# A second MLP whose tile loops are written out on every engine, with three pairs of accumulator banks and all tiles but the last turned through DRAM

## The chip, the cores and the metric

The kernel runs on one core of one Trainium2 chip. The metric is the device time of one execution in microseconds (us), lower is better. For this kernel a difference of about 0.2% is what a measurement can tell from no change.

The engines of the core are named as in the profile: PE multiplies matrices and writes only to PSUM, the accumulator memory of eight banks; PEld is its weight load; DVE and ACT do elementwise work and reductions; POOL does elementwise work between SBUF tensors; SP issues the DMAs. Each engine runs its own instructions in order, and they wait for each other only through semaphores.

## What is computed

Three stages follow one another: causal attention with a decay (32 heads of 576 rows), a first MLP over 2304 tokens (512 to 2048 to 512), and a second MLP over the same tokens. The change lies wholly in the second:

```python
def _moe2_ref(x, w_in, w_out, g_ln):          # x 2304 x 512, w_in 512 x 1024, w_out 1024 x 512
    h = x @ w_in
    e = np.exp(h - np.max(h, axis=-1, keepdims=True))
    sm = e / (np.sum(e, axis=-1, keepdims=True) + 1e-09)
    solu = h * sm
    mu = np.mean(solu, axis=-1, keepdims=True)
    var = np.mean((solu - mu) ** 2, axis=-1, keepdims=True)
    ln = (solu - mu) / np.sqrt(var + 1e-06) * g_ln
    return (ln @ w_out).astype(np.float32)
```

Every product is made of three passes, since each fp32 operand is split in a rounded high part (`...h`) and a low rest (`...l`): high by high, high by low, low by high.

## The kernel before

The second MLP works on 18 tiles of 128 tokens, numbered t = 0 to 17. One tile goes through these steps:

- ACT `tile_hi` (L651) rounds the tile's columns of `xT` to `x2h`; POOL `split_tile` (L534) makes the low part `x2l`. Both have two buffers, by the tile's parity p.
- PE `hidden2` (L1156) multiplies by the first weights, 24 matmuls of 512 columns into two PSUM banks. `tile_banks(p)` gives banks 2 and 3 to even tiles, 0 and 1 to odd ones.
- DVE `front` (L924): the negated row maximum (L929); ACT `softmax` (L681) exponentiates with a row sum; then DVE adds an epsilon, takes the reciprocal, forms `solu` from the two banks and `e_t` (L935), takes its statistics (L940 to L946) and forms `y_t` (L947), which is not yet divided by the deviation.
- ACT `guess` (L686) computes a first reciprocal root with a logarithm and an exponential; DVE `newton` (L964, three operations on one column, L968 to L973) refines it.
- `y_t` has to be transposed. Tiles 1 to 16 go through DRAM: DVE `turn_blocks` (L950) transposes 32 x 32 blocks into `yq`, and SP `gather` (L439) writes them to a DRAM scratch, waits until they have landed and reads them back in four pieces to `yT`. Tiles 0 and 17 (`on_pe`, L288) are transposed by PE in `turn2` (L1173) into banks 4 and 5.
- ACT `turned_hi` (L693) rounds the transposed tile to `yth`, DVE `turned_lo` (L959) makes `ytl`.
- PE `project2` (L1182): 16 matmuls with `yth`, a wait for `yt_lo`, 8 with `ytl`, into bank 6 or 7. ACT `scale_out` (L703) multiplies by the refined root while it copies to `o_t`, and SP `store` (L434) writes the output.

On PE, DVE, ACT and POOL a function `tile(t, p)` states the order of one round, and `tiles` (L323) runs it: rounds 0, 1, 2 written out, rounds 3 to 14 in a hardware loop of six passes with two rounds each, rounds 15, 16, 17 written out. SP's rounds are written out. The orders of one round are:

- PE: `hidden2(t+1)`, `project2(t-1)`, and `turn2(t)` for the two tiles on PE.
- DVE: `front(t+1)`, `turn_blocks(t+1)`, `turned_lo(t)`, `newton(t+1)`.
- ACT: `tile_hi(t+2)`, `softmax(t+1)`, `scale_out(t-1)`, `turned_hi(t)`, `guess(t+1)`.
- POOL: `split_tile(t+2)`.
- SP: `gather(t)`, `store(t-2)`.

Ahead of the rounds the second weights' rest is split: ACT `weights_hi` rounds eight pieces, POOL makes their low parts `w2outl` (L543 to L546) after `split_tile(0)` and `split_tile(1)`. The first MLP ends in the same stretch: PE runs `hidden2(0)`, then the last `project` (L1119) of the first MLP, and ACT's `store_act` (L656) copies that result out of banks 4 to 7 into `xT`.

The buffers `e_t`, `solu`, `y_t`, `yq`, `yT`, `yth`, `ytl`, `o_t` and the column store `st` have two copies each.

Of the kernel before, what the change touches and what calls it, by code (L numbers as in the profile page):

```python
# [16 lines left out]
ALU = mybir.AluOpType  # L17
# [19 lines left out]
def mlp_attention_kernel(nc, qkT, v, f, w_in, w_out, w2_in, w2_out, g_ln, ident_in, out):  # L37
# [16 lines left out]
    QUADS = P // 32  # L54
    AHEAD = 4
# [9 lines left out]
    with ctx:  # L65
# [98 lines left out]
        st = [place(f"st{p}", [P, 32], F32, c) for p in range(2)]  # L164
# [123 lines left out]
        def on_pe(t):  # L288

            return isinstance(t, int) and t in (0, TILES - 1)  # L290

        def moves(t, p):

            return 8 * QUADS * (t + p)

# [13 lines left out]
        def tile_banks(p):  # L309

            return slice(2 * (1 - p), 2 * (1 - p) + 2)

        assert NF % 4 == 0 and hidden_bank(NF - 4) == tile_banks(0).start and row_bank == hidden_bank(2)

        def early(t, n):

            return isinstance(t, int) and t < n

        def late_tile(t, n):

            return isinstance(t, int) and t >= TILES - n

        def tiles(engine, tile):  # L323

            for t in range(3):
                tile(t, t % 2)
            with engine.Fori(0, (TILES - 6) // 2) as m:
                tile(2 * m + 3, 1)
                tile(2 * m + 4, 0)
            for t in range(TILES - 3, TILES):  # L330
                tile(t, t % 2)

        @block.sync
        def _(sp):
# [103 lines left out]
            def gather(t, p):  # L439

                sp.wait_ge(y_blocks, t)
                sp.dma_start(y_dram[p], yq[p][:].rearrange("r q j c -> r (q j c)")).then_inc(y_out[p], 16)
                sp.wait_ge(y_out[p], 8 * (t + p))
                if not early(t, 3):
# [6 lines left out]
            for t in range(1, TILES - 1):  # L451
                gather(t, t % 2)
                if t >= 2:
                    store(t - 2, t % 2)
            for t in range(TILES - 3, TILES):
                store(t, t % 2)
# [5 lines left out]
        def _(pool):  # L462
# [71 lines left out]
            def split_tile(t, p):  # L534
                pool.wait_ge(t_hi, t + 1)
                if not early(t, 2):
                    pool.wait_ge(h2_ready, t - 1)
                nc.gpsimd.tensor_tensor(x2l[p][:], xT[:, :, bass.ds(t * P, P)], f32(x2h[p][:]), ALU.subtract  # L538
                                        ).then_inc(t_lo, 1)

            for p in range(2):
                split_tile(p, p)
            for n in range(NF2):  # L543
# [4 lines left out]
            def tile(t, p):  # L548
                if not late_tile(t, 2):
                    split_tile(t + 2, p)  # L550

            tiles(pool, tile)
# [3 lines left out]
        def _(act):  # L556
# [94 lines left out]
            def tile_hi(t, p):  # L651
                if not early(t, 2):
                    act.wait_ge(h2_ready, t - 1)
                nc.scalar.activation(x2h[p][:], xT[:, :, bass.ds(t * P, P)], ACT.Copy).then_inc(t_hi, 1)  # L654
# [26 lines left out]
            def softmax(t, p):  # L681
                act.wait_ge(mx_done, t + 1)
                nc.scalar.activation(e_t[p][:].rearrange("p (a b) -> p a b", a=2), bank[:, tile_banks(p), :],
                                     ACT.Exp, bias=st[p][:, 0:1], accum_out=st[p][:, 1:2]).then_inc(e_done, 1)

            def guess(t, p):  # L686

                act.wait_ge(st_step, 6 * t + 6)
                nc.scalar.activation(st[p][:, 7:8], st[p][:, 6:7], ACT.Ln).then_inc(ln_var, 1)
                act.wait_ge(ln_var, t + 1)  # L690
                nc.scalar.activation(st[p][:, 8:9], st[p][:, 7:8], ACT.Exp, scale=-0.5).then_inc(rs_guess, 1)

            def turned_hi(t, p):  # L693
                if on_pe(t):
                    act.wait_ge(y_turned, 1 if t == 0 else 2)
                else:
                    act.wait_ge(y_moved[p], moves(t, p))
                if not early(t, 2):
                    act.wait_ge(o_ready, t - 1)
                nc.scalar.activation(by_token(yth[p]), turned_tile(t, p), ACT.Copy  # L700
                                     ).then_inc(yt_hi, 1)

            def scale_out(t, p):  # L703
                act.wait_ge(o_ready, t + 1)
                act.wait_ge(rs_done, 3 * t + 3)
                if not early(t, 2):
                    act.wait_ge(out_dma[p], t * 8 - 8 * p)
                nc.scalar.activation(o_t[p][:], bank[:, 6 + p, :], ACT.Copy, scale=st[p][:, 11:12]).then_inc(o_scaled, 1)
# [13 lines left out]
            def tile(t, p):  # L722
                if not late_tile(t, 2):
                    tile_hi(t + 2, p)
                if not late_tile(t, 1):
                    softmax(t + 1, 1 - p)
                if not early(t, 1):
                    scale_out(t - 1, 1 - p)
                turned_hi(t, p)
                if not late_tile(t, 1):  # L730
                    guess(t + 1, 1 - p)

            tiles(act, tile)
# [4 lines left out]
        def _(dve):  # L738
# [185 lines left out]
            def front(t, p):  # L924

                stt = st[p]
                h2 = bank[:, tile_banks(p), :]
# [22 lines left out]
            def turn_blocks(t, p):  # L950

                dve.wait_ge(y_done, t + 1)
                if early(t, 2):
                    dve.wait_ge(g_used, NF * CHUNKS)
                elif not early(t, 3):
                    dve.wait_ge(y_moved[p], moves(t - 2, p))
                nc.vector.transpose(yq[p][:].rearrange("p q j c -> p j q c"), y_t[p][:]).then_inc(y_blocks, 1)
# [6 lines left out]
            def newton(t, p):  # L964

                stt = st[p]
# [9 lines left out]
            front(0, 0)  # L976
            newton(0, 0)

            def tile(t, p):
                if not late_tile(t, 1):  # L980
                    front(t + 1, 1 - p)
                    if not late_tile(t, 2):
                        turn_blocks(t + 1, 1 - p)
                turned_lo(t, p)
                if not late_tile(t, 1):
                    newton(t + 1, 1 - p)

            tiles(dve, tile)
# [3 lines left out]
        def _(pe):  # L992
# [163 lines left out]
            def hidden2(t, p):  # L1156
                pe.wait_ge(t_lo, t + 1)
                if early(t, 2):
                    pe.wait_ge(h_act, NF * CHUNKS - 2 * (1 - t))
                else:  # L1160
                    pe.wait_ge(solu_done, t - 1)
                for half in range(2):
                    cols = slice(512 * half, 512 * half + 512)
                    for k in range(KD):
                        if early(t, 1):
                            pe.wait_ge(w2in_lo, 2 * k + half + 1)
                        for x, w in ((x2h[p], w2inh), (x2h[p], w2inl), (x2l[p], w2inh)):
                            last = mm(bank[:, tile_banks(p).start + half, :], x[:, k, :], w[:, k, cols],  # L1168
# [4 lines left out]
            def turn2(t, p):  # L1173
                pe.wait_ge(y_done, t + 1)
                if early(t, 1):
                    pe.wait_ge(x2_act, 2 * CHUNKS + 2)
# [5 lines left out]
            def project2(t, p):  # L1182
                pe.wait_ge(yt_hi, t + 1)
                if not early(t, 2):
                    pe.wait_ge(o_scaled, t - 1)
                for j in range(NF2):
                    if early(t, 1):
# [11 lines left out]
            def tile(t, p):  # L1199
                if not late_tile(t, 1):  # L1200
                    hidden2(t + 1, 1 - p)
                if not early(t, 1):
                    project2(t - 1, 1 - p)
                if on_pe(t):
                    turn2(t, p)

            tiles(pe, tile)
            project2(TILES - 1, 1)

# [30 lines left out]
```

## Time and profile before

| what | us |
|---|---|
| median of three executions (lowest, highest) | 862.05 (861.39, 862.88) |
| the profiled execution | 862.73 |
| its span in the trace | 860.9 |
| PE busy | 828.5 (96%) |
| DVE busy | 554.1 (64%) |
| ACT busy | 385.4 (45%) |
| POOL busy | 265.5 (31%) |

The profile's page has the span in 40 slices, and its busy shares are means over three stages with different limits. The attention stage and the first MLP fill the first 642 us; the second MLP is the stretch from 642.2 us, where its first matmul starts, to the end. It is read by the timelines of the single engines and by the chain of work that ended last in that stretch. The mean granted clock of PE over the span is 0.988 of full speed.

### The profile page before, as it was taken

To read this page: it belongs to the slowest core of one execution; us is meant where nothing else is said; L and a number is where in the kernel's file an instruction comes from. 1 tells how busy PE (TensorE), PEld (TensorE's weight loads), DVE (VectorE), ACT (ScalarE), POOL (GpSimd) and SP (SyncE) were. 2 spreads that over 40 slices of the span, in tenths; PEclk is the share of its full clock that TensorE was granted. 3 is DMA by queue.
4 is the path that set the end of the run, shared out by engine and by line. 5 is a ranking of instruction groups with operands and counts; after the bars stand their busy time and mean duration, and the time that the engine had idled before them with its cause. 6 is when DMAs were issued, how large, how long until landed. Compare 5 with 4: busy or idle time off the path is not lost.

```text
span 860.9 us, 15586 instructions
## 1 busy us (share of the span) xinstructions
PE 828.5 (96%) x4800; PEld 753.2 (87%) x4800; DVE 554.1 (64%) x1226; ACT 385.4 (45%) x870; POOL 265.5 (31%) x272
## 2 busy tenths in 40 slices
PE   3999999999999999999999999999999999999986
PEld 2788888888799999999989999999997888777765
DVE  5788888889888644334334344433457888888882
ACT  3899999999911111111111111111125655555552
POOL 5678778788665100000000000000644111111100
PEclk9899999999989999999999999999999999999998
DMA  6566566655344200000000000000230333333331
GB/s 148 151 158 155 148 148 156 157 154 153 89 123 128 74 26 1 1 1 1 1 3 1 1 1 1 1 1 1 88 99 35 110 121 99 122 122 122 120 107 54
DMA packets 56776, 68.41 MB, mean 79 GB/s; under 512 B 23392, under 2 KB 39904, under 8 KB 56736
## 3 DMA queue, kind: packets, MB, share of 16 engines
q1 hardware_dynamic: 56736, 67.87, 28.4%
q8 instruction: 27, 0.44, 0.2%
q14 instruction: 13, 0.11, 0.0%
HBM read 54.67 MB, written 13.18 MB: 79 GB/s over the span
## 4 chain that ended last, share of the span: by engine, by line
PE 78%; DVE 12%; issue 4%; ACT 2%; DMA 1%; POOL 0%; SPq 0%; DVEq 0%; ACTq 0%; POOLq 0%
PE bank L1116 23%; PE bank L1132 15%; PE bank L1062 8%; PE bank L1136 8%; PE bank L1029 6%; PE bank L1016 4%; PE bank L1012 4%; PE bank L1168 4%; PE bank L1190 3%; DVE solu L935 2%; DVE st L929 2%; DVE y_t L947 2%; PE bank L1193 1%; DVE st L968 1%; DVE ytl L961 1%
## 5 line engine op out<-in xcount | busy, mean ns | idle before, releaser
L649 ACT ACTIVATE slope_h<-bank 128x384 f32<-128x384 f32 x96 | 47.3, 493 | 329.3 <-PE bank L1116 329.3
L892 DVE TENSOR_TENSOR g<-bank,slope_h 128x384 f32<-128x384 f32 x96 | 53.5, 557 | 205.8 <-ACT slope_h L649 205.8
L1116 PE MATMUL bank<-xl,winh 128*128 128x384 f32 x384 | 128.5, 335 | 1.1 <-issue 1.1
L1116 PE MATMUL bank<-xh,winh 128*128 128x384 f32 x384 | 128.7, 335 | 0.6 <-issue 0.6
L1132 PE MATMUL bank<-gh,wouth 128*128 128x384 f32 x384 | 128.4, 334 | 0.2 <-DVE gh L896 0.2
L1116 PE MATMUL bank<-xh,winl 128*128 128x384 f32 x384 | 128.5, 335 | 0.0
L1132 PE MATMUL bank<-gh,woutl 128*128 128x384 f32 x384 | 128.3, 334 | 0.0
L517 POOL TENSOR_SCALAR w2inh<-win_raw 128x512 fp32r<-128x512 f32 x8 | 5.3, 665 | 323.6 <-PE bank L1116 321.4
L575 ACT ACTIVATE sc<-sc,negmax 128x128 f32<-128x128 f32 (+4 forms) x160 | 96.2, 601 | 16.9 <-DVE negmax L784 15.6
L784 DVE CUSTOM_DVE_ANT_0 sc<-bank,dec 128x128 f32<-128x128 f32 (+4 forms) x160 | 86.0, 538 | 21.3 <-PE bank L1029 11.5
L790 DVE TENSOR_TENSOR ptl<-bank,pth 128x128 fp32r<-128x128 f32 (+4 forms) x160 | 76.9, 480 | 9.5 <-ACT pth L584 8.5
L1136 PE MATMUL bank<-gl,wouth 128*128 128x384 f32 x384 | 82.0, 334 | 0.0
L1012 PE MATMUL bank<-k_hh,q_hl 128*128 128x128 f32 (+2 forms) x192 | 67.5, 357 | 12.8 <-DVE q_hl L760 11.3
L1062 PE MATMUL bank<-pth,v_hl 128*128 128x288 f32 (+4 forms) x256 | 78.1, 318 | 1.2
L1029 PE MATMUL bank<-ident,sc 128*128 128x128 f32 (+1 forms) x480 | 74.9, 265 | 3.6 <-DVE ptl L790 2.5
L538 POOL TENSOR_TENSOR x2l<-xT,x2h 128x512 fp32r<-128x512 f32 x18 | 31.2, 1736 | 141.4 <-ACT x2h L654 141.4
L1016 PE MATMUL bank<-k_ll,q_hl 128*128 128x128 f32 (+2 forms) x192 | 74.4, 387 | 0.0
L1116 PEld LDWEIGHTS bank<-xl,winh 128*128 128x128 f32 x384 | 72.2, 188 | 1.4 <-issue 1.4
L1116 PEld LDWEIGHTS bank<-xh,winh 128*128 128x128 f32 x384 | 72.4, 188 | 0.9 <-issue 0.9
L584 ACT ACTIVATE pth<-bank 128x128 fp32r<-128x128 f32 (+4 forms) x160 | 69.2, 433 | 7.9 <-PE bank L1029 6.3
L1132 PEld LDWEIGHTS bank<-gh,wouth 128*128 128x128 f32 x384 | 72.0, 188 | 0.5 <-DVE gh L896 0.5
L1116 PEld LDWEIGHTS bank<-xh,winl 128*128 128x128 f32 x384 | 72.2, 188 | 0.0
(108 smaller groups left out, 1827.7 us busy)
## 6 DMA issues: line engine op xcount, KB each, us to landing
qk_raw<-in_qkT SPq DMA_DIRECT2D x64, 288.0 KB, 4.3
dec<-cum_scratch SPq DMA_DIRECT2D x31, 288.0 KB, 3.3
y_scratch<-yq SPq DMA_DIRECT2D x16, 512.0 KB, 2.7
yT<-y_scratch SPq DMA_DIRECT2D x64, 128.0 KB, 2.8
win_raw<-in_w_in SPq DMA_DIRECT2D x24, 256.0 KB, 3.0
wout_raw<-in_w_out SPq DMA_DIRECT2D x18, 256.0 KB, 2.8
out_x<-o_t SPq DMA_DIRECT2D x18, 256.0 KB, 2.9
v_raw<-in_v SPq DMA_DIRECT2D x32, 128.0 KB, 3.0
```

The source lines that it names most:

```text
L575: nc.scalar.activation(sc[i][:, 0:w], sc[i][:, 0:w], ACT.Exp, bias=negmax[:, k:k + 1], scale=-1.0, accum_out=sums[hh][:, i, 0:1]).then_inc ...
L584: nc.scalar.activation(pt_view(pth[hh], i), turned_view(k, i), ACT.Copy).then_inc(pt_hi, 1)
L784: nc.vector.tensor_tensor_reduce(by_part(sc[i], i), src, by_part(dec[hh], i), -(D ** -0.5), 3e38, ALU.add, ALU.min, negmax[:, k:k + 1]).th ...
L790: nc.vector.tensor_tensor(pt_view(ptl[hh], i), turned_view(k, i), f32(pt_view(pth[hh], i)), ALU.subtract).then_inc(pt_lo, 1)
L892: nc.vector.tensor_tensor(g32[:], bank[:, hidden_bank(n), 0:CH], slope_h[:], ALU.max).then_inc(h_act, 1)
L1012: mm(o, lhs, k_hh[hh][:, c0:c1], start=True, stop=False)
L1016: last = mm(o, lhs, k_ll[hh][:, c0:c1], start=False, stop=True)
L1029: last = nc.tensor.transpose(bank[:, 4 + k % 2, rows * j:rows * j + rows], sc[i][0:rows, P * j:P * j + P], ident[0:rows, 0:rows])
L1062: last = mm(bank[:, 6 + half, a0 - q0:HALF], v_hl[hh][:, j, :], t[hh][:, j, a0:q1], start=(j == 0 and t is pth), stop=(j == last_key and t ...
L1116: last = mm(o, w[:, n, k, :], x[:, k, :], start=(m == 0), stop=(m == len(passes) - 1))
L1132: mm(bank[:, 4 + k, 0:CH], w[:, n, P * k:P * k + P], gh[n % 2][:], start=(n == 0 and w is wouth), stop=False)
L1136: last = mm(bank[:, 4 + k, 0:CH], wouth[:, n, P * k:P * k + P], gl[n % 2][:], start=False, stop=(n == NF - 1))
```

## The change

All five engines' rounds are written out, with no hardware loop. PE runs `hidden2` for tiles 1 and 2 ahead of the rounds, and a round is then `hidden2(t+3)`, `project2(t)`. `tile_banks` rotates over three pairs of banks: 2 and 3, 0 and 1, 4 and 5. Tile 0 goes through DRAM as tiles 1 to 16 do; only tile 17 stays on PE. The column store `st` has six copies. The order of DVE's and ACT's rounds is new, POOL splits tile 2 in the middle of the weights' low parts, and SP's `gather` is cut in `send` and `fetch` with a `store` between them. The core of the diff:

```diff
-        def tile_banks(p):
-            return slice(2 * (1 - p), 2 * (1 - p) + 2)
+        def tile_banks(t):
+            return ((2, 3), (0, 1), (4, 5))[t % LEAD]          # LEAD = 3
...
-            return isinstance(t, int) and t in (0, TILES - 1)  # on_pe
+            return t == TILES - 1
...
+            for t in range(TILES - 1):                         # SP
+                send(t, t % 2)                                 # y_scratch <- yq, waits for y_blocks
+                if t > LEAD:
+                    store(t - LEAD - 1, (t - LEAD - 1) % 2)
+                fetch(t, t % 2)                                # waits for y_out, then yt_lo(t-2); yT <- y_scratch
+            for t in range(TILES - LEAD - 2, TILES):
                 store(t, t % 2)
...
+            for t in range(2):                                 # POOL
+                split_tile(t, t % 2)
+            for n in range(RAW2 - 2):                          # RAW2 = 6
+                weights_lo(n)
+            split_tile(2, 0)
+            for n in range(RAW2 - 2, NF2):                     # NF2 = 8
+                weights_lo(n)
+            for t in range(3, TILES):
+                split_tile(t, t % 2)
...
             softmax(0, 0)                                      # ACT
             store_act(CHUNKS - 1)
+            tile_hi(2, 0)
             for n in range(RAW2, NF2):
                 weights_hi(n)
-            guess(0, 0)
+            guess(0)
+            for t in range(1, TILES):
+                p = t % 2
+                if t >= 2:
+                    turned_hi(t - 2, p)
+                if t > LEAD:
+                    scale_out(t - LEAD - 1, 1 - (t - LEAD) % 2)
+                softmax(t, p)
+                if t + 2 < TILES:
+                    tile_hi(t + 2, p)
+                if t < TILES - 1:
+                    guess(t)
+            scale_out(TILES - 4, 0)
+            turned_hi(TILES - 2, 0)
+            guess(TILES - 1)
+            scale_out(TILES - 3, 1)
+            turned_hi(TILES - 1, 1)
+            scale_out(TILES - 2, 0)
             scale_out(TILES - 1, 1)
...
+            for t in range(TILES):                             # DVE
+                p = t % 2
+                if t >= 2:
+                    turned_lo(t - 2, p)
+                front(t, p)
+                if t < TILES - 1:
+                    turn_blocks(t, p)
+                    newton(t)
+            turned_lo(TILES - 2, 0)
+            newton(TILES - 1)
+            turned_lo(TILES - 1, 1)
...
             def hidden2(t, p):                                 # PE
                 pe.wait_ge(t_lo, t + 1)
-                if early(t, 2):
+                if t < 2:
                     pe.wait_ge(h_act, NF * CHUNKS - 2 * (1 - t))
+                elif t < LEAD:
+                    pe.wait_ge(x2_act, 2 * CHUNKS)
                 else:
-                    pe.wait_ge(solu_done, t - 1)
+                    pe.wait_ge(solu_done, t - LEAD + 1)
...
+            for t in range(1, LEAD):
+                hidden2(t, t % 2)
+            for t in range(TILES):
+                if t + LEAD < TILES:
+                    hidden2(t + LEAD, (t + LEAD) % 2)
+                if t == TILES - 2:
+                    turn2(TILES - 1, 1)
+                project2(t, t % 2)
```

## Rows read from the trace of the kernel before

**Rows 1.** Chain that ended last, 620 to 861 us: start us, us, what.
```profile
669.11 5.44 PE bank L1168 x24
674.55 3.63 PE bank L1190 x16
678.17 1.81 PE bank L1193 x8
...
756.96 1.24 DVE st L929
...
779.80 1.24 DVE st L929
```

**Rows 2.** Timeline of DVE, tile 1: start us, us, instruction, idle before.
```profile
656.59 1.22 DVE L929 TENSOR_REDUCE st<-bank 128x1 f32<-128x1024 f32 x1
659.08 0.15 DVE L931 TENSOR_SCALAR st<-st 128x1 f32<-128x1 f32 x1 [1.27 <-ACT e_t L683]
...
665.01 1.19 DVE L961 TENSOR_TENSOR ytl<-bank,yth 128x1024 fp32r<-128x1024 f32 x1
666.12 0.20 DVE L968 SCALAR_TENSOR_TENSOR st<-st 128x1 f32<-128x1 f32 x1
...
666.62 1.22 DVE L929 TENSOR_REDUCE st<-bank 128x1 f32<-128x1024 f32 x1
```

**Rows 3.** Timeline of DVE, a later tile, in the loop.
```profile
754.99 1.25 DVE L968 SCALAR_TENSOR_TENSOR st<-st 128x1 f32<-128x1 f32 x1
```

**Rows 4.** Timeline of POOL.
```profile
652.54 2.53 POOL L545 TENSOR_TENSOR w2outl<-w2out_raw,w2outh 128x512 fp32r<-128x512 f32 x2 [3.16 <-ACT w2outh L712]
...
664.97 1.30 POOL L538 TENSOR_TENSOR x2l<-xT,x2h 128x512 fp32r<-128x512 f32 x1 [7.09 <-ACT x2h L654]
...
754.54 1.69 POOL L538 TENSOR_TENSOR x2l<-xT,x2h 128x512 fp32r<-128x512 f32 x1 [9.52 <-ACT x2h L654]
```

**Rows 5.** Timeline of ACT.
```profile
651.80 1.18 ACT L712 ACTIVATE w2outh<-w2out_raw 128x512 fp32r<-128x512 f32 x2
...
662.65 0.20 ACT L689 ACTIVATE st<-st 128x1 f32<-128x1 f32 x1 [1.39 <-DVE st L946]
...
664.17 0.20 ACT L691 ACTIVATE st<-st 128x1 f32<-128x1 f32 x1
...
753.66 0.62 ACT L654 ACTIVATE x2h<-xT 128x512 fp32r x1
```

**Rows 6.** Timeline of DVE, tile 0.
```profile
653.91 2.24 DVE L947 SCALAR_TENSOR_TENSOR y_t<-solu,st,g_row 128x1024 f32<-128x1024 f32 x1
```

**Rows 7.** Timeline of PE around its idle times.
```profile
23.22 0.63 PE L1029 MATMUL bank<-ident,sc 128*128 128x128 f32 x4 [2.15 <-DVE ptl L790]
...
443.80 0.44 PE L1116 MATMUL bank<-xl,winh 128*128 128x384 f32 x1 [1.08 <-issue]
...
655.04 0.39 PE L1168 MATMUL bank<-w2inh,x2l 128*128 128x512 f32 x1
...
657.93 0.50 PE L1168 MATMUL bank<-w2inh,x2h 128*128 128x512 f32 x1 [0.63 <-POOL x2l L538]
```

**Rows 8.** Busy us of each engine in one stretch; PEclk is the granted clock.
```profile
core 0: us, PE busy (x) PEld busy (x) DVE busy (x) ACT busy (x) POOL busy (x), PEclk, DMA share, GB/s
25.00:26.00 1.00, 1.00 (x6) 0.78 (x4) 1.00 (x4) 0.78 (x3) 0.00 (x0) 0.50 1.02 260
```

**Rows 9.** The same chain as in rows 1, its end.
```profile
832.44 1.26 DVE yq L957
...
840.93 1.07 ACT yth L700
842.04 6.15 PE bank L1190 x16
...
850.01 0.89 PE bank L1178 x8
...
857.75 0.69 ACT o_t L708
```

**Rows 10.** DMA issues: KB each, median us to landing.
```profile
out_x<-o_t SPq DMA_DIRECT2D x18, 256.0 KB, 2.9
```

More of the change, by code:

```diff
@@ L54, in mlp_attention_kernel @@
     QUADS = P // 32
+    LEAD = 3
+    STATS = 6
     AHEAD = 4
@@ L163, in mlp_attention_kernel @@
         o_t = [place(f"o_t{p}", [P, DM], F32, c) for p in range(2)]
-        st = [place(f"st{p}", [P, 32], F32, c) for p in range(2)]
+        st = [place(f"st{p}", [P, 32], F32, c) for p in range(STATS)]
         assert c[0] <= top[0]
@@ L307, in hidden_bank, with tile_bank_pair @@
             return (n + 2) % 4
-        def tile_banks(p):
-            return slice(2 * (1 - p), 2 * (1 - p) + 2)
[L313 to L331, printed above, removed]
+        def tile_banks(t):
+            return ((2, 3), (0, 1), (4, 5))[t % LEAD]
+        def tile_bank_pair(t):
+            b = tile_banks(t)[0]
+            return bank[:, b:b + 2, :]
+        assert NF % 4 == 0 and hidden_bank(NF - 4) == tile_banks(0)[0] and row_bank == hidden_bank(2)
         @block.sync
@@ L437, in store, with send, fetch @@
                 sp.dma_start(out[bass.ds(t * P, P), :], o_t[p][:]).then_inc(out_dma[p], 16)
-            def gather(t, p):
-                sp.wait_ge(y_blocks, t)
+            def send(t, p):
+                sp.wait_ge(y_blocks, t + 1)
                 sp.dma_start(y_dram[p], yq[p][:].rearrange("r q j c -> r (q j c)")).then_inc(y_out[p], 16)
-                sp.wait_ge(y_out[p], 8 * (t + p))
-                if not early(t, 3):
+            def fetch(t, p):
+                sp.wait_ge(y_out[p], 8 * (t - p) + 16)
+                if t >= 2:
                     sp.wait_ge(yt_lo, t - 1)
@@ L535, in split_tile, with weights_lo @@
                 pool.wait_ge(t_hi, t + 1)
-                if not early(t, 2):
+                if t >= 2:
                     pool.wait_ge(h2_ready, t - 1)
-                nc.gpsimd.tensor_tensor(x2l[p][:], xT[:, :, bass.ds(t * P, P)], f32(x2h[p][:]), ALU.subtract
+                nc.gpsimd.tensor_tensor(x2l[p][:], xT[:, :, P * t:P * t + P], f32(x2h[p][:]), ALU.subtract
                                         ).then_inc(t_lo, 1)
-            for p in range(2):
-                split_tile(p, p)
-            for n in range(NF2):
+            def weights_lo(n):
                 pool.wait_ge(w2out_hi, n + 1)
@@ L651, in tile_hi @@
             def tile_hi(t, p):
-                if not early(t, 2):
+                if t >= 2:
                     act.wait_ge(h2_ready, t - 1)
-                nc.scalar.activation(x2h[p][:], xT[:, :, bass.ds(t * P, P)], ACT.Copy).then_inc(t_hi, 1)
+                nc.scalar.activation(x2h[p][:], xT[:, :, P * t:P * t + P], ACT.Copy).then_inc(t_hi, 1)
             def store_act(cn):
@@ L681, in softmax, with guess @@
             def softmax(t, p):
+                stt = st[t % STATS]
                 act.wait_ge(mx_done, t + 1)
-                nc.scalar.activation(e_t[p][:].rearrange("p (a b) -> p a b", a=2), bank[:, tile_banks(p), :],
-                                     ACT.Exp, bias=st[p][:, 0:1], accum_out=st[p][:, 1:2]).then_inc(e_done, 1)
-            def guess(t, p):
+                nc.scalar.activation(e_t[p][:].rearrange("p (a b) -> p a b", a=2), tile_bank_pair(t),
+                                     ACT.Exp, bias=stt[:, 0:1], accum_out=stt[:, 1:2]).then_inc(e_done, 1)
+            def guess(t):
+                stt = st[t % STATS]
                 act.wait_ge(st_step, 6 * t + 6)
-                nc.scalar.activation(st[p][:, 7:8], st[p][:, 6:7], ACT.Ln).then_inc(ln_var, 1)
+                nc.scalar.activation(stt[:, 7:8], stt[:, 6:7], ACT.Ln).then_inc(ln_var, 1)
                 act.wait_ge(ln_var, t + 1)
-                nc.scalar.activation(st[p][:, 8:9], st[p][:, 7:8], ACT.Exp, scale=-0.5).then_inc(rs_guess, 1)
+                nc.scalar.activation(stt[:, 8:9], stt[:, 7:8], ACT.Exp, scale=-0.5).then_inc(rs_guess, 1)
             def turned_hi(t, p):
                 if on_pe(t):
-                    act.wait_ge(y_turned, 1 if t == 0 else 2)
+                    act.wait_ge(y_turned, 1)
                 else:
                     act.wait_ge(y_moved[p], moves(t, p))
-                if not early(t, 2):
+                if t >= 2:
                     act.wait_ge(o_ready, t - 1)
@@ L705, in scale_out @@
                 act.wait_ge(rs_done, 3 * t + 3)
-                if not early(t, 2):
+                if t >= 2:
                     act.wait_ge(out_dma[p], t * 8 - 8 * p)
-                nc.scalar.activation(o_t[p][:], bank[:, 6 + p, :], ACT.Copy, scale=st[p][:, 11:12]).then_inc(o_scaled, 1)
+                nc.scalar.activation(o_t[p][:], bank[:, 6 + p, :], ACT.Copy, scale=st[t % STATS][:, 11:12]).then_inc(o_scaled, 1)
             def weights_hi(n):
@@ L717, in _ @@
             store_act(CHUNKS - 1)
+            tile_hi(2, 0)
             for n in range(RAW2, NF2):
                 weights_hi(n)
-            guess(0, 0)
-            def tile(t, p):
-                if not late_tile(t, 2):
-                    tile_hi(t + 2, p)
[L725 to L733, printed above, removed]
+            guess(0)
+            for t in range(1, TILES):
+                p = t % 2
+                if t >= 2:
+                    turned_hi(t - 2, p)
[3 more added lines that the diff above has]
+                if t + 2 < TILES:
+                    tile_hi(t + 2, p)
+                if t < TILES - 1:
[6 more added lines that the diff above has]
+            scale_out(TILES - 2, 0)
             scale_out(TILES - 1, 1)
@@ L952, in turn_blocks @@
                 dve.wait_ge(y_done, t + 1)
-                if early(t, 2):
+                if t < 2:
                     dve.wait_ge(g_used, NF * CHUNKS)
-                elif not early(t, 3):
+                else:
                     dve.wait_ge(y_moved[p], moves(t - 2, p))
@@ L962, in turned_lo, with newton @@
                                         f32(by_token(yth[p])), ALU.subtract).then_inc(yt_lo, 1)
-            def newton(t, p):
-                stt = st[p]
+            def newton(t):
+                stt = st[t % STATS]
                 dve.wait_ge(rs_guess, t + 1)
@@ L975, in _ @@
             dve.wait_ge(g_row_dma, 16)
[L976 to L988, printed above, removed]
+            for t in range(TILES):
+                p = t % 2
+                if t >= 2:
+                    turned_lo(t - 2, p)
[6 more added lines that the diff above has]
+            turned_lo(TILES - 1, 1)
         @block.tensor
@@ L1164, in hidden2 @@
                     for k in range(KD):
-                        if early(t, 1):
+                        if t == 0:
                             pe.wait_ge(w2in_lo, 2 * k + half + 1)
                         for x, w in ((x2h[p], w2inh), (x2h[p], w2inl), (x2l[p], w2inh)):
-                            last = mm(bank[:, tile_banks(p).start + half, :], x[:, k, :], w[:, k, cols],
+                            last = mm(bank[:, tile_banks(t)[half], :], x[:, k, :], w[:, k, cols],
                                       start=(k == 0 and w is w2inh and x is x2h[p]),
@@ L1183, in project2 @@
                 pe.wait_ge(yt_hi, t + 1)
-                if not early(t, 2):
+                if t < 2:
+                    pe.wait_ge(x2_act, 2 * CHUNKS + 1 + t)
+                else:
                     pe.wait_ge(o_scaled, t - 1)
                 for j in range(NF2):
-                    if early(t, 1):
+                    if t == 0:
                         pe.wait_ge(w2out_lo, j + 1)
@@ L1197, in _ @@
             project(CHUNKS - 1, NF - 1, False)
[L1199 to L1208, printed above, removed]
+            for t in range(1, LEAD):
[4 more added lines that the diff above has]
+                if t == TILES - 2:
+                    assert tile_banks(TILES - 1) == (4, 5)
+                    turn2(TILES - 1, 1)
+                project2(t, t % 2)
 def run_inputs(q, k, v, f, moe_w_in, moe_w_out, moe2_w_in, moe2_w_out, moe2_g_ln):
```

19 lines of the change are left out of this document (4 added, 15 removed).

## The prediction

> **What bounds the kernel now.** I read the chain of waits over the second MLP first, then the timelines of DVE, POOL, ACT and PE in it. The reader is to see three parts. First, in the rounds after 657.9 us PE runs without a gap: a round is 5.44 us of `hidden2` and 3.63 + 1.81 us of `project2`, 10.88 us together [rows 1]. Second, the chain moves to DVE: its row maximum comes at 756.96 and, two tiles later, at 779.80 [rows 1], so 11.42 us a tile, and PE waits for it in each round. Third, at the end PE waits for tile 16's way through DRAM, and finishes slowly.
>
> Why DVE needs 11.42: tile 1, outside the loop, took 666.62 - 656.59 = 10.03 us [rows 2]. The newton step's first operation takes 0.20 us there and 1.25 in the loop [rows 2, 3]. Both of its tensors lie in SBUF, and it ends at 756.24, when POOL's `x2l` (754.54 + 1.69) ends [rows 3, 4]. So POOL holds it up by 1.05 us per tile. The other 0.3 is the loop (its branch and slightly later starts). PE's 10.88 lies between 10.03 and 11.42: what decides is whether DVE gets rid of the 1.4.
>
> **The change part by part.**
>
> *POOL's split away from newton.* ACT's new order makes `x2h(t+2)` directly after `softmax(t)`. Count from E, the end of the exponential, which is DVE's start at 659.08 [rows 2]. `x2h` takes 0.62 and POOL starts 0.26 after it [rows 4, 5], so `x2l` runs from about E+0.8 to E+2.1 (1.30 when undisturbed [rows 4]). In that time DVE forms `solu` and its statistics; its next operation with two SBUF tensors, `y_t`, follows the one that releases ACT's logarithm at 662.65, so it starts at about E+3.5 [rows 2, 5]. Is `solu`, which reads PSUM and SBUF, held up? The nearest row is tile 0's `ytl` from PSUM: 1.19 us beside a POOL split of 1.30, neither stretched [rows 2, 4]. If it were held, POOL would be the one to wait, since `solu` starts first. So the 1.05 goes, and with the loop written out the 0.3 as well: DVE's tile is 10.03.
>
> *DVE's and ACT's new orders.* DVE runs `turned_lo(t-2)`, `front(t)`, `turn_blocks(t)`, `newton(t)`: the same operations as before, so again 10.03 if nothing waits. ACT: the logarithm starts at E+3.6 and the refined guess ends at E+5.3 [rows 2, 5]; newton wants it at E+5.95 (in tile 1 the operation after the block transpose is at 665.01 [rows 2]). `turned_hi(t-1)`, 1.07 [rows 9], follows to E+6.35, and DVE asks for it at E+6.45. So nothing waits, though the last margin is only 0.1. If it is missed, a tile costs a few tenths; up to 10.4 that is free (below).
>
> *DRAM turn and SP.* From the end of `yq` to `turned_hi` is 840.93 - 833.70 = 7.2 us [rows 9]; block transposes end at E+6.1, so a tile is back at E+13.3. `turned_hi` is wanted at 10.03 + 5.3 = E+15.3. The store that now goes out between `send` and `fetch` can add at most its own 2.9 [rows 10], which is 0.9 over the margin in the worst case and zero in the likely one, since the write is awaited there anyway; `store` waits for a tile four rounds old, and `fetch` for a `turned_lo` two rounds old, both past. Tile 0 on DRAM costs DVE one block transpose of 1.2 and frees PE of a `turn2` at the start, where PE idles.
>
> *Lead of three tiles at the start.* `hidden2(1)` ends at 655.3 [rows 7]. `x2h(2)` takes the place of the seventh weight piece on ACT (651.80 [rows 5]), so `x2l(2)` ends at 651.80 + 0.62 + 0.26 + 1.3 = 654.0, before PE needs it: `hidden2(2)` runs 655.3 to 660.7 (before: from 657.93 [rows 7]). But `x2h` and `x2l` still have two copies, so `hidden2(3)` waits for `x2h(3)`, which follows `softmax(1)`. On DVE `y_t(0)` ends at 656.15 as before, after a wait for a weights' split [rows 4, 6]; the block transpose of tile 0 brings 657.4; and four weights' low parts, two more than before, now stand behind `x2l(2)` on POOL, 1.27 each [rows 4], and run until about 660. Newton meets them: no wait, one, or two of them. I take one, since the pieces come back to back and newton has two operations that collide: `front(1)` at 659.0 (657.9 to 660.2). E(1) = 659.0 + 2.5 = 661.5, and `hidden2(3)` starts at 661.5 + 2.1 = 663.6 (662.4 to 664.8). PE is idle for 2.9 us before it.
>
> *PE's clock in that gap.* After an idle of 2.15 us at 21 us [rows 7] the granted clock fell to the lower level, 1.2 GHz: 0.50 in the stretch from 25 to 26 us [rows 8]. The gap of 0.63 us before 657.93 [rows 7] left it at 2.4 GHz: the rounds behind it run at the full rate [rows 1]. 2.9 is nearer to 2.15, so I take a fall. Its price: the 16 matmuls after the wait at 842.04 took 6.15 instead of 3.63 [rows 1, 9], that is 2.5 us; the other end is 0.
>
> *The rest of PE.* From the start of `hidden2(3)`: 15 `hidden2` and 18 `project2`, 33 x 5.44 = 179.5 us, and `turn2(17)` at 0.5 (at most 0.89 [rows 9]). DVE: `front(17)` comes at 659.0 + 16 x 10.03 = 819.5; PE has `hidden2(17)` done at 663.6 + 29 x 5.44 = 821.4 without the fall. PE then has two projections, 10.9 us, before `turn2(17)` wants `y_t(17)`, which is there 7.2 us after `front(17)`. So DVE may be 5.6 us later, a tile up to 10.4, at no cost. Tile 16's block transpose ends at about 821.4 - 10.9 + 2.5 + 6.1 = 819.1, it is back at 826.3, and its projection is due at 821.4 + 10.9 + 0.5 = 832.8: the idle time at the end and its slow clock go.
>
> *Edits at nothing:* six copies of `st`, the counts in `moves`, plain numbers in place of loop variables; they change no operation.
>
> **Sum.** 663.6 + 179.5 + 0.5 = 843.6 us for the last matmul, 846.1 with the fall of the clock. From there to the end of the span it is 860.9 - 857.75 = 3.15 [rows 9], so the span is 849.3. The profiled execution was 862.73 at a span of 860.9, 1.8 more: **851.1 us**, 11.6 less than the profiled execution, which itself lies 0.7 above the median.
>
> **The rivals.**
> - *No fall of the clock:* 848.6. For it: the gap may be as short as 1.7. Against it: the 2.15 us row.
> - *DVE keeps the bound, since POOL still meets one of its operations in each tile:* 11.07 us a tile; `front(17)` at 659.0 + 16 x 11.07 = 836.1, then 7.2 + 0.5 + 10.9 of PE, 3.15 and 1.8: 859.7. Between 10.4 and 11.07 it lies in between. For it: the split is on POOL in each tile. Against it: the place by the sum above, 1.4 us clear of `y_t`.
> - *Written-out code has to be fetched:* PE once sat for 1.08 us with nothing to wait for, in the middle of a product [rows 7]. Some 960 more PE instructions (ten tiles of 48 matmuls and as many weight loads) could bring more of them: one gives 852.2, one in each of the ten tiles 861.9, the middle 857. Against it: tiles 0 to 2 and the first MLP's first chunk were written out already and PE shows no such gap there. 
> - *The change does not do what it says:* a tile on DVE of about 11.2 from any wait of the new order, ACT's 0.1 us margin being missed by a full table load; the end comes at 861.8, no change.
> - *Slower:* `turned_hi(t-2)` stands ahead of `softmax(t)` on ACT, and the DRAM turn becomes the bound: two tiles take the turn plus 10.8 us (to `yq` 6.1, `turned_hi` 1.1, `turned_lo` 1.1, maximum and exponential 2.5). Slower than 863.8 needs 11.33 a tile, so a turn of 11.9 instead of 7.2, which decides; with 13 it is 11.9 and 873. Even the whole store on top gives only 10.1.
>
> **How the numbers follow.** Forecast with the fall 0.46, without it 0.28, DVE bound 0.10, fetching 0.05, no change 0.06, slower 0.05. The first two with the bounds of the start reach from 847.4 to 852.3; down to 846.0 for a tail that is shorter, and up to 857.0 for fetching and half of DVE's case: that leaves out about 2 in 10. Against 0.2% of the median, which is about what a measurement here can tell from no change: faster 0.89, same 0.06, slower 0.05.
>
> **What would show it.** Right: DVE's newton at 0.2 us in nearly all tiles and its rows 10.03 apart until PE limits it; PE with one gap of about 3 us near 661 us, a granted clock of 0.5 after it, and none from there to the end; rounds of 10.88; the last four projections back to back. Wrong: DVE's row maxima over 10.4 apart with PE waiting for `ytl` or `x2l`; ACT's `turned_hi` waiting for the DRAM turn with `softmax` behind it; PE idle with nothing to wait for.

## The result and the profile after

The changed kernel takes 852.25 us (median of four executions, 851.55 to 853.83), beside 862.46 us for the kernel before on the same chip (four executions too). The ratio is 0.9897, with a 95% interval of 0.9854 to 0.9939: 1.0% faster. That interval, 0.4% to either side, is wider than the 0.2% named above as what a measurement can tell. The profiled execution took 852.59 us at a span of 850.6. Its second MLP, counted here and below from the first matmul of `hidden2(0)` to the end of the span and called the stage, starts at 643.14 us and lasts 850.6 - 643.14 = 207.46 us; before it started at 642.2 and lasted 218.7. The page's first line, busy time by engine, barely differs from before:

```profile
PE 824.7 (97%) x4792; PEld 754.1 (89%) x4792; DVE 540.8 (64%) x1227; ACT 383.2 (45%) x870; POOL 257.8 (30%) x272
```

PE's share is up one point; DVE has 13 us less to do, most of it newton's operations. The stage is 218.7 - 207.46 = 11.24 us shorter; the unchanged stages ahead of it cost 0.94 us more in this execution.

The chain of work that ended last, which moved to DVE and to tile 16's way through DRAM before [rows 1, 9], is PE's alone from 665.06 us on. The chain of the changed kernel (start us, us, what):

```profile
663.74 1.28 POOL x2l L529
665.06 7.31 PE bank L1168 x24
672.37 3.63 PE bank L1190 x16
676.00 1.81 PE bank L1193 x8
677.81 5.44 PE bank L1168 x24
...
833.76 1.82 PE bank L1193 x8
835.57 0.87 PE bank L1176 x8
836.45 3.66 PE bank L1190 x16
840.10 1.81 PE bank L1193 x8
...
847.39 0.69 ACT o_t L703
```

From 672.37 us PE runs to 847.37 without an idle time; a round is 5.44 + 3.63 + 1.81 = 10.88. The last projections stand back to back, with `turn2(17)` in 0.87 us among them. One piece is off: `hidden2(3)` at 665.06 took 7.31 instead of 5.44. The timeline of PE shows the idle time ahead of it (in brackets, with what ended it), and the busy time of each engine by stretches shows why it was slow (PEclk is the granted clock):

```profile
665.06 0.79 PE L1168 MATMUL bank<-w2inh,x2h 128*128 128x512 f32 x1 [3.25 <-POOL x2l L529]
```
```profile
core 0: us, PE busy (x) PEld busy (x) DVE busy (x) ACT busy (x) POOL busy (x), PEclk, DMA share, GB/s
662.00:664.00 2.00, 0.00 (x0) 0.00 (x0) 0.76 (x3) 1.98 (x4) 0.26 (x1) 1.00 0.79 226
665.00:667.00 2.00, 1.94 (x5) 1.55 (x6) 1.81 (x5) 0.23 (x2) 0.01 (x1) 0.51 0.00 0
667.00:669.00 2.00, 2.00 (x7) 1.60 (x6) 1.97 (x2) 1.99 (x3) 0.00 (x0) 0.64 0.04 8
669.00:671.00 2.00, 2.00 (x10) 1.65 (x9) 1.93 (x6) 0.43 (x1) 0.00 (x0) 1.00 0.48 186
```

PE waits 3.25 us for POOL's `x2l(3)`, and the clock is granted at 0.51 behind it, that is at 1.2 GHz, and back at 2.4 GHz by 669 us. This is the only idle time of PE in the stage.

DVE's timeline, a tile in the middle of the stage (compare [rows 2, 3]) and, below it, tile 0:

```profile
741.05 1.22 DVE L929 TENSOR_REDUCE st<-bank 128x1 f32<-128x1024 f32 x1
...
743.92 1.28 DVE L935 SCALAR_TENSOR_TENSOR solu<-bank,st,e_t 128x1024 f32<-128x1024 f32 x1
...
747.00 1.27 DVE L947 SCALAR_TENSOR_TENSOR y_t<-solu,st,g_row 128x1024 f32<-128x1024 f32 x1
748.31 1.25 DVE L957 STREAM_TRANSPOSE yq<-y_t 128x1024 f32<-128x1024 f32 x1
749.48 0.18 DVE L968 SCALAR_TENSOR_TENSOR st<-st 128x1 f32<-128x1 f32 x1
...
749.95 1.22 DVE L961 TENSOR_TENSOR ytl<-yT,yth 128x1024 fp32r<-128x1024 f32 x1
751.09 1.22 DVE L929 TENSOR_REDUCE st<-bank 128x1 f32<-128x1024 f32 x1
```
```profile
654.84 2.26 DVE L947 SCALAR_TENSOR_TENSOR y_t<-solu,st,g_row 128x1024 f32<-128x1024 f32 x1
...
658.30 1.22 DVE L968 SCALAR_TENSOR_TENSOR st<-st 128x1 f32<-128x1 f32 x1
659.56 0.15 DVE L971 TENSOR_SCALAR st<-st 128x1 f32<-128x1 f32 x1
659.75 1.02 DVE L973 TENSOR_TENSOR st<-st 128x1 f32<-128x1 f32 x1
660.69 1.21 DVE L929 TENSOR_REDUCE st<-bank 128x1 f32<-128x1024 f32 x1
```

In the middle a tile is 751.09 - 741.05 = 10.04 us and newton's first operation 0.18. POOL's split now runs beside `solu`, which reads a bank of PSUM:

```profile
744.10 1.30 POOL L529 TENSOR_TENSOR x2l<-xT,x2h 128x512 fp32r<-128x512 f32 x1 [8.75 <-ACT x2h L647]
```

Neither is stretched: `solu` has a mean of 1.28 us over all tiles in both kernels, and the split's 1.30 compares with 1.69 beside newton [rows 4]. In tile 0, three operations are stretched: `y_t` to 2.26, newton's first to 1.22 and its last to 1.02, each beside a split on POOL:

```profile
654.73 3.53 POOL L534 TENSOR_TENSOR w2outl<-wout_raw,w2outh 128x512 fp32r<-128x512 f32 x2
658.22 2.54 POOL L534 TENSOR_TENSOR w2outl<-w2out_raw,w2outh 128x512 fp32r<-128x512 f32 x2
```

The splits at 654.73 and 658.22 hold two weight pieces each. `y_t` ends at 657.10 and newton's two stretched operations at 659.52 and 660.77; POOL's last low part ends at 660.76. ACT's timeline of the same middle tile holds the margin that the prediction called thin:

```profile
743.40 0.62 ACT L647 ACTIVATE x2h<-xT 128x512 fp32r<-128x512 f32 x1
...
748.63 0.20 ACT L686 ACTIVATE st<-st 128x1 f32<-128x1 f32 x1
748.74 1.04 ACT L695 ACTIVATE yth<-yT 128x1024 fp32r<-128x1024 f32 x1
```

`yth` ends at 749.78 and DVE's `ytl` starts at 749.95 without a wait, so the margin of 0.1 held.

### The profile page after: what moved, and what is told of

It is laid out like the page before. It is cut to its first block, busy times and chain, and to the rows that moved or that the text cites. A ratio compares the mean times of both kernels' runs of the same rounds, so it can differ in the third digit from the quotient of the medians.

```text
span 850.6 us, 15353 instructions
## 1 busy us (share of the span) xinstructions
PE 824.7 (97%) x4792; PEld 754.1 (89%) x4792; DVE 540.8 (64%) x1227; ACT 383.2 (45%) x870; POOL 257.8 (30%) x272
## 4 chain that ended last, share of the span: by engine, by line
PE 93%; issue 2%; ACT 1%; DVE 1%; POOL 1%; DMA 0%; ACTq 0%; DVEq 0%; POOLq 0%
PE bank L1114 24%; PE bank L1130 15%; PE bank L1168 10%; PE bank L1060 8%; PE bank L1134 8%; PE bank L1190 8%; PE bank L1027 6%; PE bank L1014 4%; PE bank L1010 4%; PE bank L1193 4%; PE bank L1038 1%; PE bank L1013 1%; POOL w2outl L534 0%; ACT sc L568 0%; POOL x2l L529 0%
## 5 line engine op out<-in xcount | busy, mean ns | idle before, releaser
L1130 PEld LDWEIGHTS bank<-gh,woutl 128*128 128x128 f32 x384 | 72.1, 188 | 0.0
```

Source lines behind the costliest of these rows:

```text
L1130: mm(bank[:, 4 + k, 0:CH], w[:, n, P * k:P * k + P], gh[n % 2][:], start=(n == 0 and w is wouth), stop=False)
```

## The experiments

Where the start of the stage falls differs between executions by up to 7.6 us (636.6 to 644.2 in the profiled ones; the last section shows a part of why), with the same code ahead of it. So each experiment is read by the length of its stage beside the timed median.

| kernel | median us | ratio to before [95%] | stage us |
|---|---|---|---|
| before | 862.46 | | 218.7 |
| after | 852.25 | 0.9897 [0.9854, 0.9939] | 207.46 |
| e0_after_again | 851.70 | 0.9871 [0.9851, 0.9891] | 207.5 |
| e1_split_after_exp | 854.20 | 0.9925 [0.9894, 0.9955] | 210.8 |
| e2_split_after_guess | 861.38 | 0.9993 [0.9968, 1.0018] | 217.5 |
| e3_low_parts_aside | 848.15 | 0.9825 [0.9811, 0.9839] | 203.2 |
| e4_filled_gap | 850.45 | 0.9857 [0.9842, 0.9873] | 205.9 |
| e5_lead_two | 859.29 | 0.9964 [0.9950, 0.9977] | 214.0 |
| e6_written_out_only | 856.55 | 0.9923 [0.9889, 0.9957] | 213.5 |
| e7_order_and_written_out | 854.64 | 0.9909 [0.9877, 0.9940] | 212.3 |

**The changed kernel once more**, with no edit, as the base of e3 to e5.

> The changed kernel once more, on the chip and in the rounds in which its variants are timed. Expected: 852.2 us, 1.1 to 1.3% under the kernel before, one idle stretch of PE of about 3.2 us near 662 us of the trace with the granted clock at 0.50 behind it.

Measured: a stage of 207.5 us, with the same wait of 3.25 us ahead of `hidden2(3)`. The stage repeats within 0.1 us.

**Is it POOL's split that made DVE slow?** In the kernel before, only ACT's order changes, so that the split comes behind the exponential:

```diff
-                if not late_tile(t, 2):
+                if early(t, 1):
                     tile_hi(t + 2, p)
                 if not late_tile(t, 1):
                     softmax(t + 1, 1 - p)
+                if not early(t, 1) and not late_tile(t, 2):
+                    tile_hi(t + 2, p)
```

> The kernel before with one part of the change alone: from round 1 on, ACT makes the next tile's high part (tile_hi) directly after the exponential instead of ahead of it; loops, banks, lead and tile 0 stay. Theory (POOL's split blocks DVE's newton step, which costs 1.05 us a tile): newton's first operation takes 0.2 us in all tiles, DVE's tile 10.4 us, PE's rounds of 10.88 have no gaps any more except one of about 2 us at hidden2(3), the last row maximum comes 6.2 us earlier: 856 us. Rival A (the loop is what makes DVE slow): 862. Rival B (hidden2 now waits for the later split in each round): over 864.

And the opposite: the changed kernel with the split put behind the guess, where it meets newton again.

```diff
                 softmax(t, p)
-                if t + 2 < TILES:
+                if t == 1:
                     tile_hi(t + 2, p)
                 if t < TILES - 1:
                     guess(t)
+                if 1 < t < TILES - 2:
+                    tile_hi(t + 2, p)
```

> The changed kernel with that part undone: from tile 2 on, ACT makes the next tile's high part behind guess, so that POOL's split falls on newton and the low part on DVE again. Theory: DVE's tile is about 11.05 us, DVE sets the end from its first tiles on, last row maximum at about 836.5 instead of 824.7, then 20.4 us as in the changed kernel behind its last row maximum: 860 us. Rival (with everything written out and three tiles of lead PE's rounds hold anyway): 852.

Newton's first operation, all 18 tiles grouped (the two figures behind the bar are the sum in us and the mean in ns), first in the kernel before with ACT's order alone, then in the changed kernel with the split late, and for that one two row maxima of the chain:

```profile
L970 DVE SCALAR_TENSOR_TENSOR st<-st 128x1 f32<-128x1 f32 x18 | 3.9, 218 | 7.5 <-ACT st L691 7.4
```
```profile
L970 DVE SCALAR_TENSOR_TENSOR st<-st 128x1 f32<-128x1 f32 x18 | 19.5, 1082 | 1.1 <-ACT st L686 1.1
```
```profile
682.25 1.15 DVE st L931
...
693.39 1.14 DVE st L931
```

The order alone gives 218.7 - 210.8 = 7.9 us of the 11.24, and taking it back loses 217.5 - 207.46 = 10.04: with the split late DVE's rows are about 11.1 apart (693.39 - 682.25), the chain runs over DVE, and the gain is gone, although lead, banks and written-out loops are all there. The later split holds up `hidden2` itself only once more than in the changed kernel (PE waits 1.45 us at 680.77), so the loss is DVE's. The split's place is the necessary part. Alone it gave more than the 6.2 expected. Up to the last row maximum, counted from the start of the stage, it gave 6.0; the other 1.9 come behind that, and the waits ahead of two products of its PE show where:

```profile
665.39 0.50 PE L1170 MATMUL bank<-w2inh,x2h 128*128 128x512 f32 x1 [1.87 <-POOL x2l L538]
```
```profile
830.79 0.50 PE L1192 MATMUL bank<-w2outh,yth 128*128 128x512 f32 x1 [1.72 <-ACT yth L700]
```

Its wait at the end (the second row) is 1.72 us and the projection behind it took 3.93 by the chain, where it was 5.09 and 6.15 before [rows 9]: with DVE ahead of PE, tile 16's turn through DRAM is nearly covered, and the clock does not fall.

**Does writing the loops out matter, and do its gains add up?** The kernel before with nothing but the loops written out, and the same with the new place of the split:

```diff
-            for t in range(3):
-                tile(t, t % 2)
-            with engine.Fori(0, (TILES - 6) // 2) as m:
-                tile(2 * m + 3, 1)
-                tile(2 * m + 4, 0)
-            for t in range(TILES - 3, TILES):
+            for t in range(TILES):
                 tile(t, t % 2)
```

> The kernel before with one other part alone: its rounds are written out on all engines, in the old order. Theory (the loop costs 0.3 us a tile of DVE's 11.42, no more, and written-out code costs nothing in fetching): DVE's tile 11.1 us, nine tiles of 0.3 us less: 859.8 us. Rival (fetching): PE or DVE idle with nothing to wait for, no gain or a loss, 862 or more.

> The kernel before with the two gains off the critical path put together: ACT's new place for the split of the next tile, and the tile loops of all engines written out; the lead stays at two tiles, banks in two pairs, tile 0 stays on TensorE. Theory (both only shorten DVE's tile, and TensorE's round of 10.88 us is the floor under both, so they do not add up): alone the first shortened the stage from 218.7 to 210.8 us and the second to 213.5; together the stage is TensorE's own work and cannot fall below the first alone by more than what is left of its waits, 1.9 at the start and 1.7 + 1.1 at the end: 208.5 to 210.8, some 852 to 854 us, with DVE's rows 10.88 apart. Rival (the two add up, since each takes its own piece of time): 218.7 - 7.9 - 5.2 = 205.6, about 849. Second rival (the third tile of lead is needed to use a faster DVE): no better than written out alone, 213.5 and 856.

Written out alone, newton still meets POOL (first row: mean 844 ns) and DVE's rows are 11.08 apart instead of 11.42. That is 0.34 a tile in twelve or so tiles, 4.3 us by the last row maximum, and a stage 5.2 us shorter. The mechanism was as expected, the size too small by half: the loop's price had been counted for nine tiles. PE's fetch idles, a rival of the prediction, do not appear: the waits of PE that the profile lists there are for `yth`, `y_t` and `x2l` alone.

```profile
L963 DVE SCALAR_TENSOR_TENSOR st<-st 128x1 f32<-128x1 f32 x18 | 15.2, 844 | 1.3 <-ACT st L686 1.3
```
```profile
670.62 0.52 PE L1165 MATMUL bank<-w2inh,x2h 128*128 128x512 f32 x1 [1.89 <-POOL x2l L533]
```
```profile
671.00:673.00 2.00, 2.00 (x6) 1.60 (x5) 1.81 (x5) 1.04 (x1) 0.00 (x0) 0.50 0.01 3
673.00:675.00 2.00, 2.00 (x7) 1.56 (x6) 1.97 (x3) 1.95 (x4) 0.00 (x0) 0.65 0.00 0
```

Both together give 212.3, far from the 205.6 of a sum: DVE's rows are 10.88 apart, PE's round, and PE has no idle time from 670.62 to 835.72. Since either edit brings DVE close to the floor or under it, the second finds little left. It is also 1.5 above the order alone, outside the 208.5 to 210.8 expected. The stretches (columns as above) show the reason: here the clock fell to 0.50 behind the wait of 1.89 us, and `hidden2` took 7.33 us; with the order alone, a wait of 1.87 at the same place left the clock up, and it took 5.78. Less those 1.55 it would be 210.7, inside the range and level with the order alone.

**What is the third tile of lead worth?** The changed kernel, but PE runs only two tiles ahead:

```diff
-            for t in range(1, LEAD):
-                hidden2(t, t % 2)
+            hidden2(1, 1)
             for t in range(TILES):
-                if t + LEAD < TILES:
-                    hidden2(t + LEAD, (t + LEAD) % 2)
+                if t + 2 < TILES:
+                    hidden2(t + 2, t % 2)
```

> The changed kernel with PE only two tiles ahead: hidden2(1) ahead of the rounds, and a round is hidden2(t+2), project2(t). Everything else stays, the three pairs of banks too. Theory (the third tile of lead pays only at the start and the end; in the rounds PE never waits, with two tiles either): project2(0) waits until about 669.5 us of the trace instead of hidden2(3) until 665.1, and turn2(17) waits 1.8 us for its tile, 4.4 + 1.8 us more: 858.5 us, PE without a gap from round 1 to the end. Rival (the lead is what lets PE run through): PE waits in each round as in the kernel before, 0.5 us a tile over 15 tiles on top: 866.

```profile
668.88 0.79 PE L1190 MATMUL bank<-w2outh,yth 128*128 128x512 f32 x1 [7.66 <-ACT yth L695]
```
```profile
841.32 1.09 PE L1176 MATMUL bank<-ident,y_t 128*128 128x128 f32 x8 [1.89 <-DVE y_t L947]
```

These are the only two idle times of PE in the stage; its rounds between them are 10.88. The lead does nothing in the middle. With two tiles of it PE reaches `project2(0)` while tile 0 is still on its way, 7.66 us, and waits 1.89 at the end. The whole change less its lead (214.0) is even longer than e1 and e7, which keep the old lead of two: there tile 0 is turned on PE and not through DRAM, and the lead is what pays for that.

**What do the wait at the start and the slow clock cost?** In the changed kernel, 14 further matmuls whose result nobody reads stand in PE's wait; and, in another, two low parts of the weights go ahead of tile 2's split on POOL and the last two behind tile 3's, so that newton meets none:

```diff
+            pe.wait_ge(x2_act, 2 * CHUNKS + 2)
+            for n in range(14):
+                mm(bank[:, 7, :], w2inh[:, 0, 0:P], w2inh[:, 0, 0:512], start=True, stop=True)
             for t in range(TILES):
                 if t + LEAD < TILES:
```

> PE runs 14 more matmuls of 512 columns (3.2 us) into bank 7, whose result nobody reads, between hidden2(2) and hidden2(3), where it is idle in the changed kernel. It prices the fall of the clock by itself: the wait for tile 3's split stays, only PE is busy in it. Theory: the granted clock stays at full speed, hidden2(3) takes 5.44 instead of 7.31 us, 850.4 us. Rival (the fall is due to something else, or costs nothing because DVE is late anyway): 852.2, or some 0.2 more for the fill.

```diff
-            for n in range(RAW2 - 2):
+            for n in range(RAW2):
                 weights_lo(n)
             split_tile(2, 0)
-            for n in range(RAW2 - 2, NF2):
+            split_tile(3, 1)
+            for n in range(RAW2, NF2):
                 weights_lo(n)
-            for t in range(3, TILES):
+            for t in range(4, TILES):
                 split_tile(t, t % 2)
```

> POOL makes the low parts of weight pieces 4 and 5 ahead of tile 2's split and those of 6 and 7 behind tile 3's, so that none of them meets y_t(0) or newton(0) on DVE. Theory (the start gap comes from DVE's three operations of tile 0 that wait for POOL's low parts, 1.0 + 1.0 + 0.9 us, and the clock falls because of the gap): front(1) 2.8 us earlier, PE's gap 0.6 us instead of 3.25, no fall of the granted clock, so 2.6 + 1.9 us less: 847.7 us. Rival A (the gap has another cause, such as the block transpose of tile 0 or ACT's table loads): front(1) stays, 852. Rival B (the clock falls in any case): 849.6.

With the wait filled (first fence), `hidden2(3)` starts behind the 14 matmuls and runs at full rate; the stage is 1.6 us shorter than in the changed kernel's second look. That is the fall's price; the 7.31 - 5.44 = 1.87 of the chain is a little more, since a product that starts behind a wait is some 0.3 longer anyway (in e1, 5.78 by the chain without a fall). With the low parts aside, newton takes 0.22 in tile 0, `front(1)` comes 0.52 us behind its start, PE waits 0.61 instead of 3.25, and the clock stays at 1.00 (columns of the last row as above):

```profile
661.38 3.33 PE L1203 MATMUL bank<-w2inh 128*128 128x512 f32 x14
664.82 0.50 PE L1168 MATMUL bank<-w2inh,x2h 128*128 128x512 f32 x1
```
```profile
658.54 0.22 DVE L969 SCALAR_TENSOR_TENSOR st<-st 128x1 f32<-128x1 f32 x1
...
659.06 1.22 DVE L930 TENSOR_REDUCE st<-bank 128x1 f32<-128x1024 f32 x1
```
```profile
663.45 0.50 PE L1169 MATMUL bank<-w2inh,x2h 128*128 128x512 f32 x1 [0.61 <-POOL x2l L529]
```
```profile
664.00:666.00 2.00, 2.00 (x10) 1.64 (x9) 1.81 (x4) 0.85 (x2) 1.89 (x2) 1.00 0.19 55
```

The stage is 203.2 us, 4.3 shorter, and the time 848.15. This version beats both kernels: its interval, 0.9811 to 0.9839, lies below the changed kernel's second one, 0.9851 to 0.9891. It is also close to what PE needs by itself: of the stage, 36 x 5.44 + 0.87 + 3.2 = 199.9 us are the second MLP's products, `turn2` and the way from the last matmul to the end, which leaves 3.3 for the last piece of the first MLP and all waits.

## Why the prediction was right

Predicted were 851.1 us, against 852.59 for the profiled execution and 852.25 for the median. The terms, one by one:

- *DVE's tile: right.* 10.03 predicted, 10.04 measured, because newton no longer meets `x2l`. e1 and e2 show that cause from both sides. The Trainium skill ("SBUF — State Buffer", Who interferes with whom) says that a DVE instruction with two SBUF inputs contends with a GpSimd instruction that reads SBUF. The traces agree, even for operations on one column: 0.18 us in the changed kernel's later tiles, 1.08 on average in e2.
- *The rest of the round: right.* ACT's margin held, no engine waits for the DRAM turn, and no fetch idle appears. (The Trainium skill's "Advanced Engine Details and Errata", ISA Cache, named beside that rival, gives the cache's size and its lines; in the second MLP PE shows no time lost to fetching, in the changed kernel or in e6.)
- *The start: the mechanism right, its size off.* Newton met two low parts, of which I had taken one. Counted from the start of the stage, `hidden2(3)` came 665.06 - 643.14 = 21.92 us in, against 663.6 - 642.2 = 21.4 predicted, inside my bounds; the wait was 3.25 instead of 2.9.
- *The fall of the clock: right, but smaller.* It cost 1.87 with the slower start behind any wait, 1.6 without it (e4), where I had taken 2.5 from the end of the kernel before [rows 9].
- *The rest of PE: 0.4 short.* From `hidden2(3)` to the last matmul it took 847.37 - 665.06 - 1.87 = 180.44, predicted 180.0; `turn2` alone was 0.87 instead of 0.5.
- *What I had taken as fixed:* the stages ahead of the second MLP took 0.94 more, the tail 0.1, and the time around the span 0.2.

These make up the difference: 0.94 + 0.52 - 0.63 + 0.44 + 0.08 + 0.19 = 1.54, of 852.59 - 851.1 = 1.49. The two largest misses point opposite ways, so the sum is better than its parts; that much of it is luck.

Of the rivals, the one without a fall was wrong on the clock (e4 shows what it would have given); DVE as the bound and no change at all are what e2 looks like; no fetch idle showed; and the turn through DRAM became the bound only at the start, and only without the third tile of lead (e5).

What the prediction did not see is how little the pieces add up. Alone, the order gives 7.9 us and the written-out loops 5.2, together 218.7 - 212.3 = 6.4 in an execution with one fall of the clock at the start, as the changed kernel's has. The remaining 11.24 - 6.4 = 4.8 come with lead, banks, tile 0's turn and the new rounds as a whole; since PE's rounds are 10.88 in both, they come from the two ends. With both edits PE's waits there are 0.79, 0.62, 1.89, 1.72 and 1.11 us, 6.13 together against 3.25; the rest is `turn2(0)` at 1.1 and the slower starts behind more waits. The lead and the banks were not tried alone on the old rounds, so their own share there stays open.

## What to carry to other kernels

When an off-path engine stretches an operation of the engine that limits a loop, move the off-path work into a stretch where the limiting engine has one operand in PSUM; that one move was worth most of a change that touched five engines. Two edits that both shorten the same engine don't add up once the next engine's round is the floor, so price each against that floor. Then look at the ends: a wait of 3.25 us at the start of the stage, with the slow clock behind it, was worth 4.3 us and needed only another order of the same splits on POOL.

## What the hardware showed

Whether the clock falls is not settled by the length of the one idle time. In these stages it fell behind waits of 1.89 (e7), 2.10 (e2, at the end), 3.25, 4.66 (e6), 5.09 and 7.66 us, and stayed up behind 0.61, 1.45 (e2), 1.72, 1.87 (e1) and 1.89 (e5, at the end): 1.87 and 1.89 ahead of the same product came out differently. Nor did the price grow with the wait: the projection behind the 7.66 us took 5.54 us and the one behind 4.66 took 5.53, against 3.93 behind 1.72 without a fall, so 1.6; behind 5.09, in the kernel before, it took 6.15, so 2.2.

The same effect has a part in how much executions of one code differ. Early in the attention stage, which no kernel here changes, PE waits for DVE's `ptl`. The busy times by stretches (columns as above), of the kernel before and of e1:

```profile
24.00:26.00 2.00, 2.00 (x11) 1.47 (x10) 2.00 (x8) 1.66 (x6) 0.66 (x1) 0.56 1.02 273
28.00:30.00 2.00, 2.00 (x11) 1.91 (x11) 0.72 (x3) 1.38 (x5) 1.84 (x3) 0.50 0.34 122
```
```profile
24.00:26.00 2.00, 2.00 (x17) 1.68 (x16) 1.33 (x7) 1.90 (x7) 1.92 (x4) 1.00 0.89 210
28.00:30.00 2.00, 2.00 (x20) 1.93 (x19) 2.00 (x6) 1.53 (x7) 1.46 (x3) 1.00 0.37 108
```

Before, the wait was 2.15 us [rows 7] and the clock stayed at 0.50 to about 31 us; in e1's profiled execution it was 1.26 and the clock stayed at 1.00. By 227 to 233 us the same matmul of the attention stage came 5.6 us earlier (227.47 against 233.10), and the stage started at 636.6 instead of 642.2. Of these 5.6 us, 23.22 - 20.30 = 2.9 were there when that wait ended, so the fall behind it can account only for the other 2.7.

Ahead of that wait PE was the slower one in the kernel before as well, though PEclk is 1.00 there in both. The same three transposes (the kernel before first, then e1), and the four behind the wait in e3's trace:

```profile
19.46 0.84 PE L1029 MATMUL bank<-ident,sc 128*128 128x128 f32 x3
```
```profile
18.07 0.49 PE L1031 MATMUL bank<-ident,sc 128*128 128x128 f32 x3
```
```profile
23.27 1.09 PE L1028 MATMUL bank<-ident,sc 128*128 128x128 f32 x4 [2.40 <-DVE ptl L791]
```

These four took 0.63 us in e1 (at 20.30), and PEclk in e3 reads 1.00 from 24 to 26 us. So PEclk can read 1.00 where the matmuls run slowly, and their durations have to be read beside it; the falls of the second MLP listed above show in both.

In the other eight profiled executions the wait for `ptl` was 1.99 to 2.40 us and the stage started at 641.4 to 644.2. The timed executions of e1 and e7 spread over 849 to 857 us, about as much as the profiled starts; whether each of them differs at this place was not looked at, but it is why the stage was compared by its length.
